# Two layers after an attention recurrence: one high part per tile at a first pair, turns between halves of the token sums, and a last sum taken ahead

## The diff under test

On ScalarE the four high parts of a group's first pair's differences move from behind that pair's tiles to behind the tiles of the second pair, one after each. In mixing, the turns of a batch move apart, with a quarter of the next batch's token sums (in the last batch, a tile of layer 1) between some of them; the orders of `split_u2`, `add_mix` and `split_x2` follow. In the very last group, `run` is added to the last two outputs before its last summand is known, and that summand is then added to each of them straight from PSUM; the last store goes in two halves.

```diff
@@ store_out
+                every = slice(0, S)
+                parts_ = ((2, 4, every), (0, 10, every), (1, 13, every))
+                if n == B - 1:
+                    parts_ = ((2, 4, every), (0, 12, every), (1, 13, slice(0, HALF)), (1, 14, slice(HALF, S)))
-                for d, added in ((2, 4), (0, 10), (1, 13)):
+                for d, added, cols in parts_:
                     sp.wait_ge(s_evd, 13 * (2 * n + 1) + added)
-                    sp.dma_start(out[ORDER[n], :, d, :], sumt[:, d, :]).then_inc(s_out, 16)
+                    sp.dma_start(out[ORDER[n], :, d, cols], sumt[:, d, cols]).then_inc(s_out, 16)
@@ ScalarE, mixing
-                for t in range(3):
+                for t in range(2):
                     split_u2(b, t)
                 if b + 1 < B:
                     split_x2(b + 1, 1)
-                for t in range(3, NC):
+                for t in range(2, NC):
                     split_u2(b, t)
@@ ScalarE, MLP2
                     for i in range(4):
                         block_raw(n, p, i)
                         block_hi(n, p, i)
-                    for i in SUMS:
+                        if p % 3 == 1:
+                            sum_hi(n, p - 1, SUMS[i])
+                    for i in SUMS if p % 3 else ():
                         sum_hi(n, p, i)
@@ VectorE, mixing
                 add_mix(b, 3)
-                split_u2(b, 0)
                 add_mix(b, 4)
                 if b + 1 == B:
                     w4_lo(5)
+                split_u2(b, 0)
+                add_mix(b, 5)
                 split_u2(b, 1)
-                split_u2(b, 2)
-                add_mix(b, 5)
                 if b + 1 < B:
                     split_x2(b + 1, 1)
-                else:
-                    w4_lo(6)
-                for t in range(3, NC):
+                for t in range(2, NC):
                     split_u2(b, t)
+            w4_lo(6)
@@ VectorE, added (two more entries in the table, and another order in the last group)
-                                          (None, 1, 0, ALU.add, 9), (None, 1, 1, ALU.add, 9))[e]
+                                          (None, 1, 0, ALU.add, 9), (None, 1, 1, ALU.add, 9),
+                                          (IN_A, 1, 0, ALU.add, 9), (IN_A, 1, 1, ALU.add, 9))[e]
+                last = half == 2 * B - 1
+                if last and e in (11, 12):
+                    event = 7
...
-            for e in range(13):
+            for e in (*range(9), 11, 12, 9, 13, 14):
                 added(B - 1, 1, e)
@@ TensorE, mixing (token_sums now takes one of its two banks, i)
                 for t in range(3, NC):
                     mix(b, t, 0)
                     mix(b, t, 1).then_inc(s_mix, 1)
-                    if t == 3:
+                    if t == 4:
                         turn(b, 0)
-                    if t == 4:
-                        turn(b, 1)
-                        turn(b, 2)
+                turn(b, 1)
                 if b + 1 < B:
-                    token_sums(b + 1, 0)
+                    token_sums(b + 1, 0, 0)
+                turn(b, 2)
+                if b + 1 == B:
+                    layer1(0, 0, 0)
+                turn(b, 3)
+                if b + 1 < B:
+                    token_sums(b + 1, 0, 1)
+                turn(b, 4)
+                if b + 1 < B:
+                    token_sums(b + 1, 1, 0)
                 else:
-                    layer1(0, 0, 0)
-                for t in range(3, NC):
-                    turn(b, t)
+                    layer1(0, 0, 1)
+                turn(b, 5)
                 if b + 1 < B:
-                    token_sums(b + 1, 1)
+                    token_sums(b + 1, 1, 1)
```

More of the change, by code:

```diff
@@ L611, in _ @@
                 store_out(n)
-            sp.wait_ge(s_out, 48 * B)
+            sp.wait_ge(s_out, 48 * B + 16)
         @block.gpsimd
@@ L1555, in added @@
                 else:
-                    dve.wait_ge(s_evd, 13 * half + e)
+                    dve.wait_ge(s_evd, 13 * half + (e if not last else {11: 9, 12: 10, 9: 11, 13: 12, 14: 13}.get(e, e)))
                     old = dst
@@ L1836, in _, with token_sums @@
             pe.wait_ge(s_wlo, 2 * (NA + NW3 + 1))
-            def token_sums(b, half):
+            def token_sums(b, half, i):
                 pe.wait_ge(s_x2lo, b * 2 + half + 1)
[L1840 to L1846, removed]
+                m = slice(i * P, (i + 1) * P)
+                for k in range(3 * half, 3 * half + 3):
+                    mm = three(bank[i][:, 0:DM], t1h[:, k, m], t1l[:, k, m], x2h[b % 2][:, k, :], x2l[b % 2][:, k, :],
+                               k == 0, k == NC - 1)
+                if half:
+                    mm.then_inc(s_zp, 1)
             def mix(b, t, k):
@@ L1931, in _ @@
                     for half in range(2):
-                        token_sums(b, half)
+                        for i in range(2):
+                            token_sums(b, half, i)
                     pe.wait_ge(s_wlo, 2 * (NA + NB_))
@@ L1960, in _ @@
                     for i in range(4):
-                        if n or p or i:
+                        if n or p or i > 1:
                             layer1(n, p, i)
```

## The program it belongs to

```python
def _moe2_ref(x, w_tok1, w_tok2, w_ch1, w_ch2):
    xt = x.transpose(0, 2, 1)                      # x: 4 x 768 tokens x 384
    h = np.maximum(xt @ w_tok1, 0.0) @ w_tok2      # mixing: 768 -> 256 -> 768 over the tokens
    u = x + h.transpose(0, 2, 1)
    h2 = np.maximum(u @ w_ch1, 0.0) @ w_ch2        # MLP2: 384 -> 1536 -> 384
    return (u + h2).astype(np.float32)
```

## The kernel as it stood

| | before |
|---|---|
| time, median of 3 runs | 897.53 us (896.91 to 898.12) |
| profiled execution: time, span | 898.39 us, 896.6 us |
| TensorE matmul busy | 872.8 us (97%) |
| VectorE, ScalarE, GpSimd busy | 604.3, 404.8, 209.1 us |
| chain that ended last: TensorE, VectorE, GpSimd, ScalarE, issue | 85%, 6%, 4%, 3%, 2% |

### One profiled run, no edit

One profiled execution on the slowest core, in us unless ns is written; L12 is line 12 of the kernel. 1 busy time (PEld: TensorE's weight loads), 2 busy tenths in 40 slices (PEclk: granted clock), 3 DMA queues, 4 the chain that ended last, 5 costly groups with the idle time before them and its releaser, 6 DMA issues.

```text
span 896.6 us, 15008 instructions
## 1 busy us (share of the span) xinstructions
PE 872.8 (97%) x5356; PEld 839.6 (94%) x5356; DVE 604.3 (67%) x1376; ACT 404.8 (45%) x997; POOL 209.1 (23%) x335
## 2 busy tenths in 40 slices
PE   9999999999999999999999999999999999999997
PEld 6888999999999999999999998989999999999997
DVE  6678887569777387775542257586766786677676
ACT  2764554325554235453223133464536445363452
POOL 3845343024331024330113006940000000000000
PEclk9999999999999999999999999999999999999999
DMA  9913220040220302200050038630040030001001
GB/s 255 355 37 105 61 60 28 1 119 27 61 61 27 105 25 78 60 27 1 1 203 27 27 110 260 232 138 1 1 159 1 1 124 36 1 1 53 1 1 53
DMA packets 23868, 65.64 MB, mean 73 GB/s; under 512 B 1824, under 2 KB 13728, under 8 KB 21088
## 3 DMA queue, kind: packets, MB, share of 16 engines
q1 hardware_dynamic: 22352, 54.43, 19.2%
q0 software_dynamic: 1440, 10.23, 3.0%
HBM read 48.14 MB, written 16.52 MB: 72 GB/s over the span
## 4 chain that ended last, share of the span: by engine, by line
PE 85%; DVE 6%; POOL 4%; ACT 3%; issue 2%; DVEq 0%; ACTq 0%
PE bank L1596 13%; PE bank L1598 13%; PE bank L1597 13%; PE pair L1596 10%; PE pair L1598 10%; PE pair L1597 10%; PE pair L1614 3%; PE bank L1633 3%; POOL u L733 3%; PE bank L1642 2%; PE pair L1623 2%; PE bank L1638 1%; PE pair L1610 1%; DVE kept_s L1533 1%; PE bank L1791 1%
## 5 line engine op out<-in xcount | busy, mean ns | idle before, releaser
L1356 DVE SCALAR_TENSOR_TENSOR hl<-bank,hh 128x384 fp32r<-128x384 f32 x96 | 53.3, 556 | 110.1 <-ACT hh L878 110.1
L1596 PE MATMUL bank<-u2h,w3h 128*128 128x384 f32 x288 | 97.5, 339 | 8.8 <-ACT raw_h L969 8.5
L878 ACT ACTIVATE hh<-bank 128x384 fp32r<-128x384 f32 x96 | 47.1, 491 | 130.3 <-PE bank L1598 130.1
L1596 PE MATMUL bank<-nh,w1h 128*128 128x384 f32 x288 | 101.8, 354 | 0.2 <-DVE nl L1313 0.2
L1596 PE MATMUL pair<-w2h,hh 128*128 128x384 f32 x288 | 101.3, 352 | 0.0
L1597 PE MATMUL pair<-w2l,hh 128*128 128x384 f32 x288 | 96.9, 337 | 0.0
L1598 PE MATMUL pair<-w2h,hl 128*128 128x384 f32 x288 | 96.9, 336 | 0.0
L1598 PE MATMUL bank<-nh,w1l 128*128 128x384 f32 x288 | 96.8, 336 | 0.0
L1597 PE MATMUL bank<-nl,w1h 128*128 128x384 f32 x288 | 96.8, 336 | 0.0
L1598 PE MATMUL bank<-u2h,w3l 128*128 128x384 f32 x288 | 96.5, 335 | 0.0
L1597 PE MATMUL bank<-u2l,w3h 128*128 128x384 f32 x288 | 96.4, 335 | 0.0
(11 more groups left out here) (269 smaller groups left out, 2329.2 us busy)
## 6 DMA issues: line engine op xcount, KB each, us to landing
qkap<-qka SPq DMA_DIRECT2D x15, 1011.5 KB, 6.3
vt<-v SPq DMA_DIRECT2D x16, 288.0 KB, 7.0
raw_a<-w_ch SPq DMA_DIRECT2D x6, 768.0 KB, 9.8
mid<-u SPq DMA_DIRECT2D x8, 576.0 KB, 2.8
out<-sumt SPq DMA_DIRECT2D x12, 384.0 KB, 2.3
xr<-mid SPq DMA_DIRECT2D x7, 576.0 KB, 5.5
spill<-u2h SPq DMA_DIRECT2D x6, 576.0 KB, 6.7
spill<-u2l SPq DMA_DIRECT2D x6, 576.0 KB, 7.6
```

The costliest lines, as they stand in the source:

```text
L878: act.activation(hh[:, s % 4, :], bank[s % 2][:, 0:HALF], ACT.Relu).then_inc(s_hhi, 1)
L1356: dve.scalar_tensor_tensor(out=hl[:, s % 4, :], in0=bank[s % 2][:, 0:HALF], scalar=0.0, in1=hh[:, s % 4, :].bitcast(F32), op0=ALU.max, op1 ...
L1596: pe.matmul(out_ap, wh, rh, start=first, stop=False)
```

## On the chip

The edit saved 0.85% of the run time.

| | before | after |
|---|---|---|
| time, median | 897.69 us (896.91 to 898.12) | 890.32 us (888.2 to 890.9) |
| ratio, 95% interval | | 0.9915 (0.9896 to 0.9933) |
| profiled execution: time, span | 898.39, 896.6 us | 888.2, 886.4 us |
| TensorE matmul busy | 872.8 us (97%) | 868.3 us (98%) |
| VectorE, ScalarE, GpSimd busy | 604.3, 404.8, 209.1 us | 604.0, 403.6, 207.8 us |

The change makes the kernel 7.4 us, 0.8%, faster. The work is the same, 5356 matmuls in both; what went is waiting of TensorE. Its busy time fell too, by 4.5 us: the rows of consecutive matmuls overlap (0.34 us each, 0.17 apart), those at a wait do not, and the untouched part was 1.1 us shorter in this execution.

What follows compares the result with a forecast made beforehand. From 595 us on TensorE was taken to bound the kernel, busy 274.33 of 283.00 us. The terms -8.5 + 2.4 - 2.5 + 1.2 - 0.7 summed to -8.1, so 889.4 us, range 886.3 to 892.8.

Steps and rivals of the forecast that it cites:

- The large term: In MLP2, TensorE's eight waits for ScalarE's `raw_h`, 8.5 us in total, go: -8.5 us.
- VectorE held back: In MLP2, the moved last high part delays VectorE, so TensorE waits at the third pair's `raw_h`: 0.3 us, eight times, +2.4.
- the term that failed: In mixing: -2.5 us for waits on GpSimd's sums, +1.2 for layer 1 directly behind turns in the last batch.
- the waits on GpSimd: In mixing, token sums between the turns cover most of TensorE's six waits for GpSimd's sums, 3.1 us: -2.5 us.
- two bare waits in the last batch: In mixing's last batch, layer 1 directly follows turns 2 and 5, with a 0.49 copy and 0.56 subtraction between: +1.2 us.
- The end: Behind the last product, two additions instead of three, and the first half's store leaves earlier: -0.7 us.
- The strongest way to slower: Third-pair holds of 1.5 us and two bare waits of 2 us: 12 + 4 against 11.7 gained, about 902 us; slower 0.02.

Runs made afterwards that it cites:

- the second trace of the changed kernel: The changed kernel, unaltered, measured again for another trace: 890.56 us against 897.46 before; the traced execution took 890.8 us.

## Review

### Why the prediction was right

890.32 us was measured and 889.4 forecast; the sum is near, partly by luck: MLP2 gained 2.5 us more than forecast, mixing came out 3.4 us worse, and the two errors cancel in part. The large term, a wait that goes when ScalarE's order changes, was right in its mechanism.

**The main cause of the outcome is ScalarE's order in MLP2.** In each group of three pairs, layer 1 of the second pair follows that of the first with no products between, and ScalarE had stood behind four high parts that needed VectorE's last difference before it could empty the bank that TensorE wanted. With this one move put into the kernel before, and nothing else, it took 889.76 us against 897.55: -7.8 us of the whole change's -7.4. The forecast took -8.5 for it, the idle time of eight waits. The true price of a wait was higher: matmul starts were 1.35 to 1.41 us apart across it and 0.28 behind it, where 0.17 is the pace, so 1.3 us each and about 10.7 in all. Less the 2.3 us given back, below, that makes 8.4, and MLP2 was 8.4 us shorter in the trace of this move alone (288.13 against 296.49). A row's idle time counts from the modelled end of the matmul before, and so leaves out the overlap that is lost.

**VectorE held back: wrong in place, and right in size by luck.** The forecast gave back 2.4 us at `raw_h` of the third pair, since the last of the moved high parts keeps VectorE, which works in order, from the second pair's work. That `raw_h` was done at 647.0 us and TensorE came for it at 647.2: no wait. The delay was passed on instead. In the second group of each batch VectorE also adds six residuals, and from 788 to 807 us it is busy for 18.21 of 19 us (the fourth figure of the line, behind the length, TensorE and its weight loads; 16.27 in the same stretch of the kernel before, from 795.1 to 814.1 us):

```profile
788.00:807.00 19.00, 18.43 (x107) 18.11 (x106) 18.21 (x38) 8.44 (x17) 0.00 (x0) 1.00 0.06 22
```

There it is late with the output sums, which empty the banks that the products of `kept_h` (the kept products) need. In the timeline of the kernel after:

```profile
806.62 0.45 PE L1604 MATMUL bank<-kept_h,wch 128*128 128x384 f32 x1 [0.57 <-DVE sumt L1568]
```

Four such waits have gaps between matmul starts of 0.90 to 1.27 us (0.36 to 0.70 before), 2.3 us more in all. With the last high part taken one tile earlier they went back to 0.36 to 0.71, and the kernel took 887.88 us, 2.4 less, with VectorE still busy for 17.76 of 19 us there: its load alone does not make the waits. All in all MLP2 became 8.6 us shorter in the traces, against 6.1 forecast.

**Mixing: the term that failed.** The forecast had -2.5 for the waits on GpSimd and +1.2 for two bare waits in the last batch, where layer 1 follows a turn with nothing between, -1.3 together. The moves in mixing alone made the kernel 2.3 us slower (899.89 against 897.55), and with them left out of the changed kernel it took 887.66 instead of 890.56. The first three batches did gain, 2.0 us up to the first product of the last batch's `mix`; a new wait of 0.7 us for VectorE's low part of the token sums just ahead of it is within that. The last batch was mis-sized, in two steps, and lost 2.5 us with the clock held and 4.1 with its fall. Each bare wait was taken as a copy and a subtraction of half a microsecond; the queues of two in-order engines stood before them. In the kernel after, behind turn 1 and turn 2 (585.50):

```profile
584.79 1.74 DVE L1471 TENSOR_TENSOR wcl<-wcs,wch 128x768 fp32r<-128x768 f32 x1
585.50 0.82 PE L1867 MATMUL bank<-ident,u 128*128 128x128 f32 x6
...
586.45 0.54 DVE L1486 TENSOR_TENSOR u2l<-pair,u2h 128x384 fp32r<-128x384 f32 x1
586.92 0.54 DVE L1480 TENSOR_TENSOR u<-pair,x2h 128x384 f32<-128x384 f32 x1
587.38 1.00 DVE L1486 TENSOR_TENSOR u2l<-bank,u2h 128x384 fp32r<-128x384 f32 x2
588.44 0.44 PE L1604 MATMUL bank<-u2h,w3h 128*128 128x384 f32 x1 [2.12 <-DVE u2l L1486]
```

VectorE splits a weight for 1.74 us, then has three operations to do (two low parts and an addition) before the one that TensorE needs, the second of the two at 587.38: 2.12 us of idling. Behind turn 5 the low part was in time, but `raw_h` stood on ScalarE behind the copy from that turn and one of weights:

```profile
592.85 0.49 ACT L938 ACTIVATE u2h<-bank 128x384 fp32r<-128x384 f32 x1 [1.34 <-PE bank L1867]
593.24 0.83 ACT L944 ACTIVATE wch<-wcs 128x768 fp32r<-128x768 f32 x1
...
593.97 0.48 ACT L973 ACTIVATE raw_h<-bank 128x384 f32<-128x384 f32 x1
594.48 0.53 ACT L982 ACTIVATE one_h<-raw_h 128x384 fp32r<-128x384 f32 x1
594.50 0.44 PE L1604 MATMUL bank<-u2h,w3h 128*128 128x384 f32 x1 [1.69 <-ACT raw_h L973]
```

1.69 us more. Secondly, the forecast had no term for the clock: behind the 2.1 us of idling TensorE's granted clock fell to 0.52 for 3.5 us in one trace of the changed kernel, which cost 1.65 us. With the last batch alone in its old order both waits and the fall of the clock were gone, and the kernel took 886.79 us, 3.5 less.

**The end.** Forecast -0.7, shown in the traces 1.0: from the last product's start to the end 4.99 us before and 3.99 after.

So the sum in the traces is -8.6 in MLP2 (forecast -6.1), +2.1 in mixing (forecast -1.3) and -1.0 at the end (forecast -0.7). The strongest way to slower was that the delayed VectorE holds TensorE at the third pair for 1.5 us each time and the bare waits cost 2 us each. The second came true, at 2.1 and 1.7 us; the first did not, and what VectorE's delay cost elsewhere was 2.3 us in all, so both were too small beside ScalarE's move.

### What to carry to other kernels

Where one engine empties the banks that TensorE waits for, its program order must put that first and work whose inputs come late behind it; but what is put off delays whoever waits for it in order, and the wait then surfaces where that engine has least slack, which is not the next place one looks at. A gain found by spreading work holds only where there is filler: the same order that won 2.0 us in three batches lost more in the last, where the filler, layer 1, itself needed what the turns had just made. Price a wait by the distance of the starts on both sides of it, not by its idle time alone, and add the clock if it is long.

### What the runs showed of the hardware that was not expected

- Around a single wait of 2.1 us TensorE's clock fell to 1.2 GHz for about 3.5 us. It did so in three of the four traces that have this wait, once within the wait and twice behind its end, by 0.2 us and, in the second trace of the changed kernel, 1.4. Behind the wait of 1.7 us, and at the eight of 1.0 to 1.1 us in the kernel before, it stayed at full. The mean granted clock of the executions agrees: 0.997 or 0.998 in 20 of the 21 executions of kernels that have it, 0.999 or 1.0 in all 12 of the three other kernels made for the experiments (0.998 to 1.0 for the kernel before). This fits the Trainium skill ("TensorE: Matmul & The Clock Gate", "What's actually happening"), by which the slow clock is the default and activity releases it; the same section says that the number of slow matmuls at a kernel's start varies from run to run, and here, in mid-kernel, one execution, the first profiled, escaped.
- VectorE's subtractions of 128x768 weights took 1.16 and 1.74 us while GpSimd was adding (0.96 to 1.31 in the kernel before), and two of them 1.82 us together behind GpSimd's last sum (593.85 us in the first trace after). The Trainium skill ("GPSIMD Engine Reference", "1. Specifications") has GpSimd share its SBUF interfaces with VectorE, with contention for VectorE's instructions with two SBUF inputs; the trace agrees, though no run takes GpSimd's work away alone.
- The untouched part of the kernel, up to the first token sum, ended between 526.58 and 528.04 us in the eight traces. A span of one trace is thus good to about 1.5 us, and stages have to be compared instead.
